# Attention with scores three half tiles ahead of the turn, and a fourth buffer of probabilities

**Profiler page.** How to read it: one execution, slowest core, us unless ns; L and a number is a source line. 1 busy time by engine, 2 the same in 40 slices (tenths; PEclk the granted TensorE clock), 3 DMA queues, 4 the chain that set the end, 5 groups by cost and what they waited for, 6 DMA issues and landing times.

```text
span 762.3 us, 15442 instructions
## 1 busy us (share of the span) xinstructions
PE 673.4 (88%) x5250; PEld 469.1 (62%) x5250; DVE 364.1 (48%) x1529; ACT 183.5 (24%) x638; POOL 204.3 (27%) x279
## 2 busy tenths in 40 slices
PE   0679898897799999942799999999999999999995
PEld 0568787786699998831564554645555555454552
DVE  6568888687332222257656374473654636300000
ACT  0457676671121112200010211102111111111210
POOL 5276768631333332320102102021020210320001
PEclk9889999999999999965599999999999999999998
DMA  9697988586690659310607034070340702570000
GB/s 231 142 261 211 283 237 252 156 291 211 235 368 25 244 190 408 136 10 24 221 22 279 28 136 156 14 278 28 112 181 14 276 31 87 206 278 15 28 14 28
DMA packets 63451, 120.89 MB, mean 159 GB/s; under 512 B 9940, under 2 KB 22236, under 8 KB 63208
## 3 DMA queue, kind: packets, MB, share of 16 engines
q1 hardware_dynamic: 51368, 89.16, 35.2%
q10 hardware_dynamic: 6480, 14.73, 6.3%
q0 software_dynamic: 5552, 16.31, 6.1%
HBM read 105.95 MB, written 15.80 MB: 160 GB/s over the span
## 4 chain that ended last, share of the span: by engine, by line
PE 73%; DVE 8%; DMA 8%; POOL 5%; issue 4%; ACT 1%; ACTq 1%; POOLq 0%; DVEq 0%; SPq 0%
PE bank L1188 23%; PE bank L1203 22%; PE bank L1047 5%; PE bank L1032 5%; PE bank L904 3%; PE bank L1117 3%; PE bank L926 2%; POOL weights L651 2%; PE bank L914 2%; POOL scratch L681 2%; DMA rows<-mix,idx_out 2%; DMA mix<-rows,idx_in 2%; DMA scratch<-in_k_turned 1%; PE bank L1150 1%; PE bank L937 1%
## 5 line engine op out<-in xcount | busy, mean ns | idle before, releaser
L1188 PE MATMUL bank<-scratch,weights 128*128 128x384 f32 x512 | 177.0, 500 | 0.2 <-issue 0.2
L1203 PE MATMUL bank<-weights,scratch 128*128 128x512 f32 x384 | 175.2, 601 | 0.0
L1188 PEld LDWEIGHTS bank<-scratch,weights 128*128 128x128 f32 x512 | 94.9, 193 | 62.5 <-issue 9.9
L1203 PEld LDWEIGHTS bank<-weights,scratch 128*128 128x128 f32 x384 | 69.8, 190 | 70.5 <-issue 68.3
L1261 ACT ACTIVATE scratch<-shared,neg_max 128x120 f32<-128x120 f32 x192 | 73.4, 383 | 45.7 <-DVE neg_max L1402 23.9
L904 PE MATMUL bank<-scratch 128*128 128x120 f32 x384 | 58.9, 301 | 21.7 <-POOL scratch L687 19.9
L1364 ACT ACTIVATE scratch<-bank 128x384 f32<-128x384 f32 x64 | 31.4, 490 | 152.9 <-PE bank L1188 152.9
L904 PEld LDWEIGHTS bank<-scratch 128*128 128x128 f32 x384 | 52.8, 211 | 22.9 <-issue 20.1
L855 POOL DMA_INDIRECT out<-scratch,idx x24 | 24.3, 1014 | 149.0 <-ACT scratch L1370 147.2
L681 POOL TENSOR_TENSOR scratch<-scratch,row_inv 128x480 f32<-128x480 f32 x48 | 47.3, 986 | 56.3 <-DVE row_inv L1412 55.4
L1402 DVE CUSTOM_DVE_ANT_0 shared<-bank,scratch 128x120 f32<-128x120 f32 x192 | 42.7, 279 | 25.4 <-PE bank L904 23.8
(11 more groups left out here) (250 smaller groups left out, 877.4 us busy)
## 6 DMA issues: line engine op xcount, KB each, us to landing
weights<-in_moe_w SPq DMA_DIRECT2D x20, 2048.0 KB, 7.7
scratch<-in_moe_w SPq DMA_DIRECT2D x8, 2048.0 KB, 17.5
mix<-in_v_rows SPq DMA_DIRECT2D x48, 192.0 KB
weights<-in_moe_w ACTq DMA_DIRECT2D x16, 512.0 KB, 5.3
scratch<-in_k_turned SPq DMA_DIRECT2D x16, 400.0 KB, 7.8
scratch<-in_q_turned SPq DMA_DIRECT2D x48, 128.0 KB, 5.5
weights<-in_v ACTq DMA_DIRECT2D x24, 192.0 KB, 4.9
rows<-row SPq DMA_DIRECT2D x12, 272.0 KB, 3.9
```

What stands on the lines that cost most here:

```text
L1188: last = mm(hb2[f % 2][:, 0:CAP], w1_sb[odd][:, c, f * P:(f + 1) * P], xT2[odd][:, c, :], start=(c == 0), stop=(c == C - 1), skip_group_ch ...
L1203: last = mm(yb2[c % 2][:, :], hT2[odd][:, f, c * P:(c + 1) * P], w2_sb[odd][:, f, :], start=(f == 0), stop=(f == FC - 1), skip_group_check ...
```

**Old kernel.**

- median of 3 runs: 762.04 us (758.29 to 762.7)
- the profiled execution: its time, its span: 764.25 us, 762.3 us
- busy over the span: PE, DVE, ACT, POOL: 88%, 48%, 24%, 27%
- from 100 to 120 us: PE, DVE, ACT, POOL busy: 18.61, 16.33, 14.44, 14.21 us of 20
- from 100 to 120 us: granted clock of TensorE, share of the DMA engines: 1.00, 0.94
- from 140 to 160 us: PE busy, granted clock, DMA share: 17.76 us of 20, 0.91, 0.62

**Task.**

```python
k_sum = k.reshape(B, H, nb, block, D).max(axis=3)        # block 32, nb 24
v_sum = v.reshape(B, H, nb, block, D).mean(axis=3)
scores_l = scale * q @ k.T                               # kept where |i - j| < 16
scores_s = scale * q @ k_sum.T + log(block)
scores_all = concatenate([scores_l_masked, scores_s])
a = exp(scores_all - max(scores_all))
a = a / (sum(a) + 1e-9)
attn_out = a @ concatenate([v, v_sum])
x = attn_out as rows (3072, 512)
x = moe(x)       # skip gate, best of 8 experts, 512 -> 1024 -> 512
return moe2(x)   # 8 experts, 384 tokens each, chosen greedily by score
```

**Change tried.** The depth of the look-ahead becomes 3: in turn g, scores, masks and exponentials are those of half tile g + 3, and the inversion that of g + 2. The probabilities get a fourth buffer, in a part of the space for the experts' weights that is free until then, and the inverses a third. The next batch's block maxima are taken one turn earlier on VectorE; the edge copies and maxima on GpSimd stand, from the second batch on, one half tile earlier in its own count, beside a count that itself runs one turn ahead.

```diff
-    PR = 3
+    PR = 4
+    LEAD = 3
...
-        probs = [part(HP, W) for _ in range(PR)]
+        probs = [part(HP, W) for _ in range(PR - 1)]
+        probs.append(weights01[:, WEIGHTS:WEIGHTS + HP * W].rearrange("p (h w) -> p h w", h=HP))
...
-        row_eps = sb("row_eps", [P, 2, HP])
-        row_inv = sb("row_inv", [P, 2, HP])
+        row_eps = sb("row_eps", [P, 3, HP])
+        row_inv = sb("row_inv", [P, 3, HP])
...
-                inv = row_inv[:, g % 2, :].rearrange("p (h o) -> p h o", o=1).to_broadcast([P, HP, W])
+                inv = row_inv[:, g % 3, :].rearrange("p (h o) -> p h o", o=1).to_broadcast([P, HP, W])
...
-                    elif n == 8:
+                    if n == (8 if b == 0 else 7):
                         put_edges(nx, slice(0, 2))
                         put_edges(nx, slice(2, HP))
-                    elif n == 9:
+                    if n == 8:
                         maxima(nx)
...
-            score(0)
-            score(1)
+            for g in range(LEAD):
+                score(g)
             for g in range(HT + 2):
-                if g + 2 < HT:
-                    score(g + 2)
+                if g + LEAD < HT:
+                    score(g + LEAD)
...
-            exps(0)
-            exps(1)
+            for g in range(LEAD):
+                exps(g)
...
-                if g + 2 < HT:
-                    exps(g + 2)
+                if g + LEAD < HT:
+                    exps(g + LEAD)
...
-                if g >= 2:
-                    dve.wait_ge(s.p_scaled, g - 1)
-                v_.tensor_scalar(row_eps[:, g % 2, :], row_sum[:, g % 2, :], 1e-9, None, ALU.add).then_inc(s.row_chain, 1)
+                if g >= 3:
+                    dve.wait_ge(s.p_scaled, g - 2)
+                v_.tensor_scalar(row_eps[:, g % 3, :], row_sum[:, g % 2, :], 1e-9, None, ALU.add).then_inc(s.row_chain, 1)
                 dve.wait_ge(s.row_chain, g + 1)
-                v_.reciprocal(row_inv[:, g % 2, :], row_eps[:, g % 2, :]).then_inc(s.inv_made, 1)
+                v_.reciprocal(row_inv[:, g % 3, :], row_eps[:, g % 3, :]).then_inc(s.inv_made, 1)
...
             invert(0)
+            mask_scores(2)
+            invert(1)
             for g in range(HT + 2):
-                if g + 2 < HT:
-                    mask_scores(g + 2)
-                if g + 1 < HT:
-                    invert(g + 1)
+                if g + LEAD < HT:
+                    mask_scores(g + LEAD)
+                if g + LEAD - 1 < HT:
+                    invert(g + LEAD - 1)
...
-                if g // NH + 1 < B and g % NH in (6, 7):
-                    block_max(g // NH + 1, g % NH * 2 - 12)
-                    block_max(g // NH + 1, g % NH * 2 - 11)
+                if g // NH + 1 < B and g % NH in (5, 6):
+                    block_max(g // NH + 1, g % NH * 2 - 10)
+                    block_max(g // NH + 1, g % NH * 2 - 9)
```

**Estimate beforehand.** TensorE's waits for GpSimd's scaling were taken to bound the gain: 12.3 us outside the filling, - 2.8 for the transfer - 2 for VectorE and the keys + 1 for the clock = 8.5 us, so 753.5 us, between 747 and 760 us.

**After the run.** New time over old: 0.9919, so faster.

The changed kernel takes 756.17 us (median of 20 runs, 750.95 to 760.34), the kernel before 762.13 us (median of 20 runs, 758.26 to 767.1): a ratio of 0.9919, 95% interval 0.9897 to 0.9941. By this ratio it is 6.2 us faster, with an interval of 4.5 to 7.9 us (the two medians stand 6.0 us apart).

A forecast was written before the change was run, and what follows sets the result against it.

The forecast's parts named there:

- faster by over 1%: Whole kernel: the chance given to a gain of over 1%, 0.54.
- within 1%: Whole kernel: the chance given to a time within 1% of before, 0.41.
- 12.3 us of waits: Attention, TensorE waiting for GpSimd's scaling: 18.0 us in 14 waits, less 5.7 us of filling, leaves 12.3 us.
- the 1 us for the clock: Attention: about 1 us given back for turns run at a lower clock after a stop.
- The constants, a wait of 2.24 us and a transpose of 1.11 us: Late in attention: constants made on GpSimd cost TensorE 2.24 us of waiting and a transpose of 1.11 us.
- the transfer of v, 2.8 us: Stop at 46.86 us: GpSimd waits 2.81 us for v, which arrives no sooner; 2.8 us taken off.
- the first batch's stop: Attention at 46.86 us: this stop isn't cured, as GpSimd itself waits 2.81 us for v.
- VectorE and the keys, 2 us: Attention: VectorE's copy has no more slack, keys are wanted a turn or two earlier; 2 us taken off.
- The filling, 5.7 us: Attention before the first transpose: 5.7 us of the 18.0 us of waits fills the pipeline and stays.

**Why the prediction was nearly right.**

The prediction was 753.5 us, between 747 and 760, from a gain of 8.5 us; measured were 756.17 us and a gain of 6.2 us (4.5 to 7.9), 0.8%. The direction and the mechanism were right, the gain was put somewhat too high, and that it came so near is in part luck, as shown below; "faster by over 1%" was given more chance than "within 1%", which came.

**The main cause.** Two half tiles ahead, GpSimd finishes the scaling just before TensorE transposes, so all that GpSimd does between two scalings beyond its idle 1.6 us of a turn (2.61 us less 0.99 of scaling) stops TensorE. A third half tile gives it one turn more. Most of the gain comes from one place, the two bursts of constants late in attention: from the transpose of half tile 34 to that of 38 the kernel took 15.56 us before and 10.73 after. With the constants alone spread over six turns, at two half tiles ahead, these turns took 10.55 us and the whole kernel was 4.8 us faster (2.4 to 7.2), and with the third half tile and the spread constants together it stood at 0.9915 of before (0.9877 to 0.9953), where the change alone stands at 0.9919: for the most part the same microseconds, not further ones. That the third half tile is what absorbs them, extra work showed: 3.03 us more on GpSimd behind a scaling made a turn 4.05 us long at two ahead and left it at 2.58 us at three. The depth came together with the fourth buffer of probabilities and the third of inverses; no run parts the two. The earlier block maxima and edge copies alone did nothing (762.51 us, ratio 1.0011, 0.9985 to 1.0038).

**What repeats from trace to trace.** There is one trace of each kernel, but four of them look two half tiles ahead (the kernel before, and it with the constants spread, with the maxima earlier, with extra work) and four look three ahead (the changed kernel, and it with the constants spread, with the queries sooner, with extra work). Between the same transposes they show:

| stretch | two ahead | three ahead |
|---|---|---|
| half tiles 0 to 9 | 31.0 to 32.1 us | 31.3 to 32.9 us |
| 9 to 34 (folds, keys) | 72.8 to 74.3 us | 70.0 to 74.8 us |
| 34 to 38, constants in two bursts | 15.2 to 16.0 us | 10.7 us in all three |
| 38 to 47, no extra work | 22.8 to 23.0 us | 20.5 us in all three |
| behind the last transpose | 585.7 to 588.9 us | 587.9 to 589.3 us |

Two gains stand clear of the spread: some 4.8 us at the constants and 2.3 us in draining, 7.1 us together. Where the folds stand, 3.7 us were gained in the pair of traces compared above (about 1 us of it is a stretch at the low clock, near 126 us, that only the trace of the kernel before shows), but two of the other traces three ahead, at 74.7 and 74.8 us, are no faster there than those two ahead. What the folds gain and what the new waits for transfers cost can't be told apart; by the medians they come to about 6.2 - 7.1 = -0.9 us together, an estimate from the measured gain and the two clear rows.

**Why 8.5 us came near 6.2.** Of the 12.3 us of waits that the prediction counted, 3.3 us stood at the constants; with the 1 us for the clock that made at most 4.3 us, where 4.8 us was gained. It had nothing for draining, where 2.3 us was gained. And it left 12.3 - 3.3 - 2.8 - 2 = 4.2 us for all other places, mostly folds, where the estimate above leaves -0.9. Two gains too small or missing made up for most of one too large, so the nearness of the sum is in part luck.

**The prediction's 12.3 us of waits for the scaling, outside the filling.** It took them as the whole that could go. Of these 4.8 us stayed (9.2 us in the changed kernel, less the filling's 4.4), so 7.5 us went. That is also what the prediction's 12.3 - 2.8 - 2 gives, but only by number: the 2.8 us stood for one wait for v and the 2 us for VectorE and the keys, and the 4.8 us that stayed are another sum, 2.0 us of it in the first batch.

**The constants, a wait of 2.24 us and a transpose of 1.11 us at the lower clock.** The wait and its price were read rightly. The transpose behind that wait ran at about half the speed of one at full clock (0.60 us), and the next one came 4.10 us later instead of 2.61, so 1.5 us at this one place, where the prediction gave back about 1 us for the clock in all. The granted clock from 130 to 150 us was 0.91 before and 1.00 after. The Trainium skill, "TensorE: Matmul & The Clock Gate", section "🔬 Part 1: The HAM clock gate (the "warmup" mystery)", says that the slow clock is the state of rest and that work lifts it; here the trace agrees, with 1.11 us for the transposes right behind the stop of 2.24 us and 0.60 us when busy. Behind shorter stops, of 1.03 and 1.42 us, the same transposes of the kernel before took 0.66 and 0.65 us. How long the stop was doesn't decide alone: behind 1.40 us at 125.73 us they took 0.93 us and the next ones came 4.13 us later, and at the same place, with the constants spread, 0.65 and 2.62 us behind 1.42 us.

**What the prediction took off for the transfer of v, 2.8 us.** It was right that the first batch's stop isn't cured, and that the piece of v comes no sooner (GpSimd begins that fold at 46.86 us before and at 46.95 after). It counted one stop of GpSimd and not what a GpSimd that runs a turn earlier meets elsewhere. Its waits for v were 3.0 us before and 9.3 us after (2.3 to 4.3 us in the four traces two ahead, 9.3 to 14.0 in the four three ahead): it asks a turn earlier for pieces whose requests ScalarE still issues in the same turns. Part of these waits the depth covers; how much of them reaches TensorE no run priced. The stretch from half tile 0 to 9 was 1.3 us longer in the changed kernel's trace, but traces of one depth differ by as much among themselves (31.0 to 32.1 and 31.3 to 32.9 us). There TensorE also waits 3.6 us for the queries of half tiles 8 and 9, which it wants a turn sooner; all its waits for queries were 1.6 to 1.8 us two ahead and 4.5 to 8.4 us three ahead, where they weren't requested sooner. With these queries requested ahead of the keys that wait went, and the time stayed (756.33 us); in its trace the next transpose then waited 4.18 us for GpSimd, and GpSimd 3.74 us for v.

**What it took off for VectorE and the keys, 2 us.** The direction is borne out: GpSimd waits 1.0 us for keys where it had waited for none, and TensorE 0.9 us for VectorE's copies of the transposed probabilities (0.9 to 2.9 us in the four traces three ahead, nothing in the four two ahead). From 100 to 130 us the DMA engines are at a share of 1.00 where they were at 0.93. With the earlier maxima and edge copies alone, two ahead, the time was that of the kernel before; at three ahead no run priced this term by itself.

**The filling, 5.7 us, which it said stays.** As a wait it shrank by 1.3 us, to 4.4, though the first transpose began no sooner (30.26 us before, 30.78 after): a fourth half tile's scores now stand before the first transpose, in time in which TensorE waited anyway, and are missing at the end. The stretch from half tile 38 to 47 became 2.3 us shorter, this being part of it; the prediction had no term for that.

**What stays open.** The profiled executions differ by 9.2 us and the medians by 6.0. The turns account for the former, 9.5 us from the first transpose to the last; the two profiled runs lie 2.1 us above and 1.1 us below their medians, which is the rest. Each kernel has one trace, so how its own turns vary is only known by likeness, from the table above. What the third half tile is worth once the constants are spread isn't resolved either: by the ratios to before, 0.9937 with the constants spread two ahead, 0.9919 for the change and 0.9915 for both, it is 1.4 to 1.7 us, with intervals that overlap. The 2.3 us in draining, which only the traces three ahead have, speak for a gain of about this size. In single traces, 137.67 us from first to last transpose two ahead with the constants spread and 133.65 in the changed kernel, it looks larger; but behind the last transpose, where the two kernels have the same work, the former trace is 3.0 us shorter, so single traces don't settle microseconds.

**What to carry to other kernels.**

Before deepening a pipeline, ask what the stops that it would absorb are made of: where one engine's occasional bursts cause them, cutting the burst to fit that engine's idle time in a turn gave here most of the gain (4.8 of 6.2 us) with no buffer. A deeper pipeline also lets the engine with slack run ahead to inputs that are requested on another engine's clock; here its waits for v went from 3.0 to 9.3 us. To move the requests along with it is the next thing to try; no run here did it for v. And take away one wait for a transfer only after looking for what ends a moment later on another engine: here a 3.6 us wait for queries went and a 4.2 us wait stood behind it.

**What the runs showed of the hardware.**

The same addition on GpSimd, 96 x 512 in f32, took 1.01 us with both inputs the same and in place (3.03 us for three), and 1.25 us in a fold with two different inputs (2.50 us for two). Which of the differences makes this wasn't tried. VectorE's addition on 128 x 4 took 0.17 us where it began at 107.78 us, 0.02 us ahead of the second addition of a fold on GpSimd, and 1.03 us where a fold's addition had begun 0.26 us ahead of it, at 110.09 us. In the kernel before:

```profile
107.78 0.17 DVE L1410 TENSOR_SCALAR row_eps<-row_sum 128x4 f32<-128x4 f32 x1
107.80 1.27 POOL L651 TENSOR_TENSOR weights<-weights 96x512 f32<-96x512 f32 x1
...
110.09 1.27 POOL L651 TENSOR_TENSOR weights<-weights 96x512 f32<-96x512 f32 x1
110.35 1.03 DVE L1410 TENSOR_SCALAR row_eps<-row_sum 128x4 f32<-128x4 f32 x1
```

The Trainium skill, "SBUF — State Buffer", section "🔬 SBUF: two separate sides", says that VectorE in its faster modes and GpSimd take turns at one pair of ports, each for a whole instruction. The trace agrees in this place: VectorE's instruction ends at 111.38 us, as the fold's does at 111.36. It does so too beside the constants: an addition of VectorE that began at 136.06 us took 1.45 us and ended at 137.51, 0.02 us behind the end of a GpSimd instruction of 1.57 us. That these additions run in one of the faster modes no row shows.
